# Retention and two expert layers on one core: the order of VectorE's low parts and GpSimd's start, in the first half

## What was changed

The list entry PL becomes PL0, ahead of T0, and PL1, behind it: each takes one half of p's low part. WE moves from ahead of T0 to behind U. GpSimd waits, at the head of a tile's passes (PK), until both halves of p's low part for the tile before are done; the first three tiles are excepted. The first tiles' list and two tables of extra work go by the new names. No arithmetic changes.

```diff
-STEP = [("PK", 0), ("PV", 0), ("L1a", 2), ("SC", 1), ("WE", 1), ("T0", 3), ("PL", 1), ("L1b", 2),
-        ("DL", 1), ("T1", 3), ("EX", 2), ("ST", 1), ("WS", 0),
-        ("O0", 1), ("SH", 1), ("U", 2), ("PQ", 0), ("PN", 0),
-        ("L2a", 3), ("O1", 1), ("YT", 4), ("SL", 1), ("SQ", 2), ("L2b", 3), ("CEN", 2), ("VAR", 2), ("WH", 0),
+STEP = [("PK", 0), ("PV", 0), ("L1a", 2), ("SC", 1), ("PL0", 1), ("T0", 3), ("PL1", 1),
+        ("L1b", 2), ("DL", 1), ("T1", 3), ("EX", 2), ("ST", 1), ("WS", 0),
+        ("O0", 1), ("SH", 1), ("U", 2), ("WE", 1), ("PQ", 0),
+        ("PN", 0), ("L2a", 3), ("O1", 1), ("YT", 4), ("SL", 1), ("SQ", 2), ("L2b", 3), ("CEN", 2), ("VAR", 2), ("WH", 0),
         ("WD", 0)]
...
-        early = {(1, "PL"): (0,), (1, "PQ"): (1,), (1, "O1"): (2, 3),
+        early = {(1, "PL1"): (0,), (1, "PQ"): (1,), (1, "O1"): (2, 3),
...
-        late = {"PL": [("TA", 0)],
+        late = {"PL1": [("TA", 0)],
...
                 if name == "PK":
                     q = raw[:, par, 0, :]
                     loaded(pool, ld_kq, t, b)
+
+                    if not (isinstance(b, int) and b == 0 and t < FIRST + 1):
+                        wait(pool, pl_done, b, t - 1, 2, 1)
                     pool.tensor_tensor(q, q, qsc, ALU.mult).then_inc(q_sc, 1)
...
-                elif name == "PL":
-                    for g in range(2):
-                        wait(dve, ph_done, b, t, 2, g)
-                        dve.tensor_tensor(p_l[:, g, :], p_m[:, g, :], p_h[:, g, :].bitcast(F32),
-                                          ALU.subtract).then_inc(pl_done, 1)
+                elif name in ("PL0", "PL1"):
+                    g = int(name == "PL1")
+                    wait(dve, ph_done, b, t, 2, g)
+                    dve.tensor_tensor(p_l[:, g, :], p_m[:, g, :], p_h[:, g, :].bitcast(F32),
+                                      ALU.subtract).then_inc(pl_done, 1)
```

More of the change, by code:

```diff
@@ L264, in build @@
             elif n == 1:
-                first = [("SC", 1), ("PK", 0), ("PL", 1), ("DL", 1), ("ST", 1), ("O0", 1), ("PV", 0),
+                first = [("SC", 1), ("PK", 0), ("PL0", 1), ("PL1", 1), ("DL", 1), ("ST", 1), ("O0", 1), ("PV", 0),
                          ("PQ", 0)]
```

## What the kernel has to compute

```python
def _attn_ref(q, k, v):                     # 4 x 8 heads x 768 x 64
    gamma = 1.0 - 2.0 ** (-5.0 - np.arange(H, dtype=np.float32))
    scale = 1.0 / np.sqrt(D)
    for t in range(S):
        state = gamma[None, :, None, None] * state + np.einsum('bhd,bhe->bhde', k[:, :, t], v[:, :, t])
        y[:, :, t] = scale * np.einsum('bhd,bhde->bhe', q[:, :, t], state)
    return y

def _moe_ref(x, w_in, w_out, g_ln):         # 3072 x 512, 512 x 1024, 1024 x 512
    h = x @ w_in
    e = np.exp(h - np.max(h, axis=-1, keepdims=True))
    solu = h * e / (np.sum(e, axis=-1, keepdims=True) + 1e-09)
    mu = np.mean(solu, axis=-1, keepdims=True)
    var = np.mean((solu - mu) ** 2, axis=-1, keepdims=True)
    return ((solu - mu) / np.sqrt(var + 1e-06) * g_ln) @ w_out

def _moe2_ref(x, w_in, w_out):              # 3072 x 512, 512 x 2048, 2048 x 512
    h = x @ w_in
    return (h * np.cos(h)) @ w_out
```

## Baseline

| | before |
|---|---|
| profiled execution, time / span | 953.58 us / 951.8 us |
| TensorE matmuls busy | 923.4 us, 97% |
| VectorE busy | 715.0 us, 75% |
| ScalarE busy | 563.0 us, 59% |
| GpSimd busy | 294.4 us, 31% |
| 200 to 300 us: PE, DVE, ACT, POOL busy | 99.11, 89.41, 64.83, 74.21 us |
| granted TensorE clock, 200 to 300 us | 1.00 |

### Its profile

One profiled execution on the slowest core, in us unless ns is written; L12 is line 12 of the kernel. 1 busy time (PEld: TensorE's weight loads), 2 busy tenths in 40 slices (PEclk: granted clock), 3 DMA queues, 4 the chain that ended last, 5 costly groups with the idle time before them and its releaser, 6 DMA issues.

```text
span 951.8 us, 14589 instructions
## 1 busy us (share of the span) xinstructions
PE 923.4 (97%) x4912; PEld 821.7 (86%) x4912; DVE 715.0 (75%) x1052; ACT 563.0 (59%) x923; POOL 294.4 (31%) x282
## 2 busy tenths in 40 slices
PE   3799999999999999999999999999999999999998
PEld 3588888888888888888989999999999999999997
DVE  7979799988999799977656586566766566766564
ACT  5656656657657567546645475555665455656453
POOL 2366777777786767751000000000000000000000
PEclk9799999999999999999999999999999999999999
DMA  7423364443563453528696444734446544454301
GB/s 279 154 68 117 101 228 164 157 175 138 183 231 116 162 191 138 200 87 275 242 314 216 114 123 126 239 111 125 114 126 214 153 117 122 114 184 122 110 11 66
DMA packets 106520, 148.18 MB, mean 156 GB/s; under 512 B 7408, under 2 KB 77040, under 8 KB 106480
## 3 DMA queue, kind: packets, MB, share of 16 engines
q1 hardware_dynamic: 106480, 147.69, 47.5%
HBM read 112.01 MB, written 35.65 MB: 155 GB/s over the span
## 4 chain that ended last, share of the span: by engine, by line
PE 71%; DVE 19%; ACT 4%; issue 4%; DMA 1%; DVEq 0%; POOL 0%; SPq 0%; POOLq 0%
PE bank L321 23%; PE bank L323 23%; PE bank L324 23%; DVE p_l L1123 3%; DVE s_l L1142 2%; DVE wo_out L1223 2%; DVE p_m L1116 2%; ACT q_h L777 2%; DVE z_l L1203 2%; DVE nmax L1169 2%; ACT x_h L795 1%; DVE s L1134 1%; DVE s L1139 1%; PE bank L627 1%; DVE x_l L1149 1%
## 5 line engine op out<-in xcount | busy, mean ns | idle before, releaser
L321 PE MATMUL bank<-yc_h,ring 128*128 128x384 f32 x448 | 151.5, 338 | 0.0
L323 PE MATMUL bank<-yc_l,ring 128*128 128x384 f32 x448 | 151.3, 338 | 0.0
L324 PE MATMUL bank<-yc_h,ring 128*128 128x384 f32 x448 | 151.0, 337 | 0.0
L1049 POOL TENSOR_TENSOR y_raw<-y_raw,t 128x768 f32<-128x768 f32 x4 | 7.4, 1855 | 362.5 <-DVE yc_l L1234 362.5
L1252 DVE SCALAR_TENSOR_TENSOR gg<-turns,c 128x768 f32<-128x768 int32 x64 | 61.0, 953 | 63.8 <-ACT turns L866 63.8
L872 ACT ACTIVATE gg<-gg 128x768 f32<-128x768 f32 x64 | 54.2, 846 | 80.2 <-DVE gg L1259 80.1
L866 ACT ACTIVATE turns<-c 128x768 int32<-128x768 f32 x64 | 54.2, 847 | 79.1 <-DVE c L1322 76.6
L321 PEld LDWEIGHTS bank<-yc_h,ring 128*128 128x128 f32 x448 | 84.1, 188 | 8.0 <-issue 0.5
L323 PEld LDWEIGHTS bank<-yc_l,ring 128*128 128x128 f32 x448 | 84.2, 188 | 7.2
L321 PE MATMUL bank<-w1i_h,x_h 128*128 128x512 f32 x192 | 78.8, 410 | 6.9 <-DVE work L1175 3.7
L324 PEld LDWEIGHTS bank<-yc_h,ring 128*128 128x128 f32 x448 | 84.1, 188 | 0.0
(11 more groups left out here) (129 smaller groups left out, 2473.3 us busy)
## 6 DMA issues: line engine op xcount, KB each, us to landing
ring<-w_split SPq DMA_DIRECT2D x224, 256.0 KB, 2.8
w_split<-w_out SPq DMA_DIRECT2D x16, 896.0 KB, 6.0
w2o_split<-wo_out SPq DMA_DIRECT2D x16, 512.0 KB, 5.5
w2o<-w2o_split SPq DMA_DIRECT2D x8, 1024.0 KB, 8.3
raw<-kT SPq DMA_DIRECT2D x24, 256.0 KB, 2.7
raw<-qT SPq DMA_DIRECT2D x24, 256.0 KB, 3.0
raw<-kn SPq DMA_DIRECT2D x24, 256.0 KB, 3.6
raw<-vn SPq DMA_DIRECT2D x24, 256.0 KB, 4.6
```

The lines of the kernel that those rows point to most:

```text
L321: eng.matmul(dst, ah, bh, start=first and i == 0, stop=False, skip_group_check=read_between)
L323: eng.matmul(dst, ah, bl, start=False, stop=False, skip_group_check=read_between)
L324: m = eng.matmul(dst, al, bh, start=False, stop=last_one and i == n - 1, skip_group_check=read_between)
```

## Measured

Faster: a run takes 0.82% less time than it did.

The changed kernel takes 944.49 us (median of 4 runs, 944.02 to 944.57) against 952.06 us (4 runs, 951.91 to 952.61): ratio 0.9918, 95% interval 0.9901 to 0.9936, 7.6 us faster. Made again in a later comparison it took 944.25 us against 952.43 us, ratio 0.9917 (0.9903 to 0.9931). The profiled execution took 944.52 us with a span of 942.7 us.

A forecast was written before the change was run, and what follows sets the result against it. TensorE was taken to bound the first half, so only its waits for p's low part could be regained: 0.18 us in each of about 22 tiles, 4.0 us. 951.99 - 4.0 = 948.0 us, range 945.0 to 951.2 us.

The forecast's parts named there:

- The direction and the place: First half: TensorE's wait for p's low part, ahead of p's product with v, goes; chance of faster 0.74.
- 5.0 us that TensorE's queue waited for p's low part: Between 120 and 400 us: waits in 13 places, about 16 tiles, taken as 0.3 us a tile.
- that cut: First half: 0.3 us a tile lowered to 0.18 for waits hidden behind matmuls and some returning at z's low part.
- the count of 22 tiles: First half: the saving of 0.18 us counted in each of about 22 tiles, 4.0 us.
- The discount: First half: part of each wait hides behind the matmul in flight, some returns at z's low part; 0.18 us counted.
- this very tile: The tile shown in the prediction's rows: matmuls idle 0.43 us ahead of the first product of p and v.
- Behind u the moved pass should cost nothing: Output weights' low-part pass (1.36 us), placed behind u: free, as VectorE is then over 1 us ahead.
- one of two things taken off the way to p's product: Ahead of p's product: the 1.36 us output weights' pass goes; the other is GpSimd's passes beside p's low part.
- GpSimd's delay: GpSimd's tile passes begin 2.8 us later, at about 245.3 us; q's low part about 0.5 us later or less.
- 1.9 us of slack: From the end of q's low part (255.63 us) to TensorE's first score load (257.51 us); covers GpSimd's delay.

## Review

### Why the prediction was wrong

**The measured outcome.** The kernel is 7.6 us faster because TensorE no longer waits for VectorE in the first half, where it lost 2.66 us a batch of six tiles: 350.44 us became 342.55 us from tile 3's scores to tile 23's. VectorE's results came too late for TensorE by 0.32 to 0.36 us in a usual tile and 1.31 us in one tile of six. Two things made it so: GpSimd's passes ran beside its own and stretched them (p's low part to 1.35 us a step from 0.68), and both steps of p's low part stood behind z's low part while VectorE's time ahead of z's was spent on the output weights' pass, whose result is needed only in the second half.

**The direction and the place were right.** The prediction had TensorE waiting for p's low part, the wait gone and the kernel faster. It went. The wait was shown to be of VectorE's making in two ways: with GpSimd's new wait alone and the old list the kernel took 945.44 us; with the new list alone and no new wait on GpSimd, 944.82 us. The two do not add: each alone takes away nearly all of the wait, and nothing is left for the other. The two edits that make up the new list are no such cures by themselves: p's low part split alone gave 955.43 us, the output weights' pass moved alone 950.18 us.

What decides is when two of VectorE's results are ready. Tile 13, in us after the tile's first score load, worked out from the timelines (in the changed kernel TensorE starts the second transposes at 5.68 and p's product at 6.07, without a wait):

| version | p begins | z's low part ends | first step of p's low part ends | p's product starts |
|---|---|---|---|---|
| before | 3.10 | 6.26 | 7.35 | 7.40 |
| moved pass alone | 2.90 | 6.05 | 6.71 | 6.76 |
| split alone | 2.39 | 7.24 | 6.64 | 7.68 |
| GpSimd's wait and moved pass | 3.03 | 6.17 | 6.77 | 6.82 |
| GpSimd's wait alone | 2.58 | 5.72 | 6.32 | 6.38 |
| the change | 2.48 | 5.63 | 4.55 | 6.07 |

**The size was wrong.** The prediction divided the 5.0 us that TensorE's queue waited for p's low part by 16 tiles, 0.3 us a tile, and then cut it. The step that failed is that cut: "part of each wait hides behind the matmul still in flight, and some will return at z's low part just before, so I count 0.18 us in each of about 22 tiles, 4.0 us". The measured loss was 0.32 to 0.36 us in usual tiles and 1.31 us in the second tile of each batch of six, a mean of 0.44 us a tile (2.66 / 6), two and a half times the 0.18. Over the whole stretch from tile 3 to 23 it was 7.9 us in 20 tiles; the first three of them lost only 0.3 us, so the count of 22 tiles was some five too high and hid a part of the error. The discount was for something that is not there: where the trace before has TensorE's queue waiting 0.67 us and 0.34 us for p's low part, the stretch was longer by 0.70 and 0.37 us. And the sum took one releaser, p's low part with 5.0 us. The other waits of TensorE's queue from 120 to 400 us, from the kernel before (in total, times, longest):

```profile
PEld bank L627 <- DVE z_l L1203: 1.3, 5, 0.3
PEld bank L627 <- issue: 0.8, 3, 0.3
```

5.0, 1.3 and 0.8 us in 16 tiles are 0.44 us a tile, which is what the tiles lost. Most of the latter two stood in the second tile of a batch. For the 0.8 us the view names no releaser ("issue"); the program has these transposes wait for VectorE's centring pass, which in the tile shown ended 0.12 us ahead of them:

```profile
239.74 0.74 DVE L1189 TENSOR_SCALAR work<-work,nmu 128x1024 f32<-128x1024 f32 x1
...
240.60 0.42 PEld L627 LDWEIGHTS bank<-ident,work 128*128 128x128 f32 x4 [0.28 <-issue]
```

The last tile of a batch updates no state and the next one adds no state term, so TensorE has less to do in them (16.91 and 16.03 us against 17.80) and runs ahead of VectorE; in the tile behind them it waited at three places, 0.34 us ahead of the first transposes, 0.30 ahead of the second, 0.70 ahead of p's product. The prediction showed this very tile as if it were a usual one and priced only waits for p's low part. Nothing of the wait came back at z's low part: TensorE's queue has no wait left from 120 to 400 us.

**"Behind u the moved pass should cost nothing" held only because p's low part is split.** The prediction also counted the pass, 1.36 us, as one of two things taken off the way to p's product. It was not in the way, as the hole described below shows. In the whole change it costs nothing that can be measured: with the output weights' pass left where it was, and the rest of the change in place, the kernel took 943.69 us in two comparisons, against 944.49 and 944.25 us. But with GpSimd's wait and no split, the move made it 948.77 us against 945.44. And with the split and no wait on GpSimd it was worth 10.6 us, 944.82 against 955.43. ScalarE copies p twice and then z before VectorE can begin z's low part: that start lay 2.45 to 2.59 us behind p's wherever the passes between fitted, and p itself takes 1.28 us. The 1.18 us between are a hole. Taking the output weights' pass out of it brings z's low part no sooner (with the move alone it began 2.45 us after p, against 2.48) unless something useful goes in, and the split puts half of p's low part in. What the move alone did give, 1.9 us, lay in the first step of p's low part, which took 0.74 us and not 1.16. The split by itself, with the output weights' pass in place and GpSimd free to start, overfills it: 1.36 and 1.76 us of slowed passes ahead of z's low part, and 955.43 us.

**GpSimd's delay was judged rightly in its outcome.** The prediction had GpSimd's passes begin 2.8 us later, q's low part come about 0.5 us later or less, and 1.9 us of slack cover that. Counted from the tile's scores, in the same tile, the passes began 2.5 us later and q's low part ended 1.0 us sooner: the idle time ahead of it is gone, and k's and v's passes and the scaling between them are 1.3 us shorter together. As the tile itself is 1.3 us shorter, 1.5 us of slack are left; the least of any tile is 1.1 us, in the first of a batch. There is not much more to spend: with GpSimd made to wait until z's second low part (by the changed kernel's timeline 1.7 us longer) the kernel took 962.67 us, of which some 4 us are an estimate for the granted clock, which fell to 0.50 for 3.4 us in three places there.

**The two engines' shared access.** With the old list, a step of p's low part took 0.68 us when GpSimd was made to wait and up to 1.77 us when it was not. In the changed kernel GpSimd's pass over k fell from a mean of 1.60 us to 1.30, that over v from 1.74 to 1.30. Means from 120 to 400 us, ns:

| pass | operands of VectorE's or GpSimd's op | before | after |
|---|---|---|---|
| VectorE, p's low part | both from SBUF | 1321 | 686 |
| VectorE, output weights | both from SBUF | 1461 | 916 |
| VectorE, state's low part | both from SBUF | 1785 | 1197 |
| VectorE, centring | one, from SBUF | 753 | 1311 |
| VectorE, z's low part | PSUM and SBUF | 677 | 690 |
| GpSimd, k's low part | both from SBUF | 1595 | 1301 |
| GpSimd, v's low part | both from SBUF | 1738 | 1300 |

The Trainium skill, SBUF — State Buffer, section "Who interferes with whom", says that a VectorE instruction with two SBUF inputs contends with a GpSimd instruction that reads SBUF, that one with at most one SBUF input outside the two-port modes does not, and that `tensor_scalar` can enter such a mode. The table agrees: z's low part, with one input in PSUM, took 0.67 to 0.69 us in every version. The centring pass, a `tensor_scalar` with one SBUF input, shows that the contention was moved and not abolished: it took 0.74 us before and takes up to 1.79 us now, beside GpSimd's pass over the state's k. Which mode it ran in, no trace here shows. That costs nothing here, as TensorE waits for nothing from 120 to 400 us.

**What bounds it now.** From tile 3 on TensorE takes 17.48, 16.58 and 16.01 us in the three kinds of tile, and three versions reach the same from tile 3 to 23: the change (342.55 and 342.56 us), the change without the move of the output weights' pass (342.50 and 342.49), and the change with GpSimd released by the first half of p's low part (342.52). As TensorE waits for neither there, more ordering of VectorE and GpSimd can gain nothing in that stretch. No version tried is clearly faster than the change.

### What to carry to other kernels

Measure the loss of a bottleneck engine by the distance between like instructions of successive tiles, not by one wait's row: that distance holds the waits for every releaser, and shows the tile in which a long loss sits. Before a pass is moved off a path, see whether it stands in a hole that another engine sets; a pass in a hole is free, and the same pass elsewhere is not. Two cures for the same shortage do not add, so ask of each what the other leaves; and where an engine is held back, find the loop it closes, since idle time in that loop is no slack.

### What was not expected of the hardware

TensorE was busy 99.11% of the stretch from 200 to 300 us before and lost 2.4% all the same: matmuls of 512 columns started 0.23 us apart and are drawn 0.39 us long, so a wait up to about 0.16 us leaves no idle time at all, and a longer one only its rest.

The start differs between executions of one kernel by the granted clock. Three profiles from 40 to 50 us, the changed kernel twice and then the change with the output weights' pass left in place:

```profile
40.00:50.00 10.00, 8.18 (x30) 6.42 (x31) 9.34 (x14) 6.37 (x12) 3.55 (x4) 0.59 0.33 106
```

```profile
40.00:50.00 10.00, 8.18 (x40) 6.46 (x38) 9.63 (x15) 6.37 (x13) 3.32 (x4) 0.87 0.34 106
```

```profile
40.00:50.00 10.00, 7.73 (x24) 6.14 (x25) 9.10 (x16) 6.38 (x13) 3.77 (x5) 0.53 0.33 106
```

At a mean granted clock of 0.59, 0.87 and 0.53, between the levels of 1.2 and 2.4 GHz, tile 3's scores began at 64.50, 63.20 and 65.80 us, and the spans were 942.7, 941.4 and 944.0 us. In the 65 us ahead of it TensorE had waited for VectorE, for q's low part alone 14.1 us. So the profiles of the kernel before and of the changed kernel differ by 9.1 us of span (951.8 and 942.7), of which 7.9 us are the change and 1.2 us lie ahead of tile 3's scores (65.67 and 64.50 us). Those are within what two executions of one kernel differ by there: the change without the move of the pass had them at 63.24 and 65.80 us. What decides the level at the start was not tried.
